# First layer of a two-layer feed-forward kernel: square and high/low split of g through the product's PSUM bank

## The chip, the cores and the metric

The kernel runs on one core of one Trainium2 chip. The metric is the device time of one execution, in microseconds (us). TensorE does the matrix products, ScalarE and VectorE the element-wise work, GpSimd a part of the attention's products, and SyncE and ScalarE issue the transfers.

## The reference

```python
def _attn_ref(r, k, v, w, u):                      # (4, 8, 768, 48) each
    for t in range(S):
        cur = np.einsum('bhd,bhe->bhde', u[None] * kt, vt)
        y[:, :, t] = np.einsum('bhd,bhde->bhe', rt, state + cur)
        state = w[None, :, :, None] * state + np.einsum('bhd,bhe->bhde', kt, vt)

def _moe_ref(x, w_in, w_out):                      # x: (3072, 384), d_ff = 2048
    r = np.maximum(x @ w_in, 0.0)
    return (r * r @ w_out).astype(np.float32)

def _moe2_ref(x, w_a, w_b, w_out):                 # d_ff = 1536
    return ((x @ w_a) * (x @ w_b) @ w_out).astype(np.float32)
```

The output is `moe2(moe(attention))`. The change concerns `r * r` in `_moe_ref` only.

## The kernel before

The 3072 tokens are worked in 6 blocks of 512 (`BLOCKS`, `BT`). Each matrix operand is held as a high part in float32r and a low part, the rest; a product is three matmuls: high by high, high by low, low by high.

**First layer.** It has `N1` = 16 steps a block, 96 in all. The text calls them steps 0 to 95 (`s = n * N1 + f`). Step s has an up-projection `up` (nine 128x512 matmuls, L614 to L616, into the PSUM bank `hid[f % 2]`, which is bank 5 or 6) and a down-projection `down` (nine matmuls: six that read `g_hi`, L630 and L631, and three that read `g_lo`, L634). TensorE's program is software-pipelined by two steps: in round s it issues up(s+2), then attention work if some is placed there, then down(s). Between up(s) and down(s) four element-wise operations make g in order:

1. `read_relu` on ScalarE (L784): positive part, `g_raw <- hid`.
2. `square` on VectorE (L1026): `g_raw <- g_raw * g_raw`.
3. `square_hi` on ScalarE (L790): `g_hi <- g_raw`, rounded to float32r; it waits for `down_done` of step s-2, whose `g_hi` half it overwrites.
4. `square_lo` on VectorE (L1031): `g_lo <- g_raw - g_hi`.

`g_raw`, `g_hi` and `g_lo` have two halves each, used in turn. up(s+2) writes the same bank as up(s), and waits for `h_read` of step s, which is the end of operation 1. Operation 1 of step s+2 overwrites `g_raw` of step s, and waits for operation 4 of step s.

**Beside it.** During blocks 0 to 4 of the first layer the attention of later tokens is worked in between, by tables of step numbers (`place`, `beside`). A unit of 128 rows has a turn (eight transposes of k and r, L493), which VectorE scales (`scale_k` L986, `scale_r` L993; `sum_diagonal` L976), scores (L523), a mask on VectorE (`copy_predicated`, L1008), and a mix (L539 with the state, L552, L562). `mix(e, s)` also issues the scores of unit e+1. Those go to the bank pair (6, 7), so bank 6 is shared with the odd steps' `hid`, and there `score` waits for `h_read` of step s+1. GpSimd makes the products of k, u and r (L422, L428), the tail (L433), the decayed state (L441) and the diagonals (L450) for each unit, all of them from SBUF to SBUF. In block 0 one weight tile a step is loaded by ScalarE's queue and split into high (ScalarE, L318) and low (VectorE, L324: SBUF, SBUF to SBUF). Steps 4, 6, 8 and 10 have a mix, and turns stand in rounds 2, 3, 5, 7, 9 and 12. In later blocks a block has four turns and four mixes and no weight split.

VectorE and ScalarE run their instructions in the order written. In round s VectorE's order is `square(s+2)`, turn or mask work, `keep_state` (L1021), `square_lo(s+2)`, later-placed scaling, the split of x (L1043), the low half of a weight tile. A turn that stands behind `square_lo` (rounds 3, 5, 7 and 9) is scaled behind it.

**Second layer.** It uses banks 5 and 6 for `x @ w_a`, banks 0 and 1 for `x @ w_b` (`prod`), and makes the product as `prod * g_raw` (L1122: PSUM, SBUF to SBUF), with its own copies L889, L892 and L1125.

Of the kernel before, what the change touches and what calls it, by code (L numbers as in the profile page):

```python
# [22 lines left out]
ACT = mybir.ActivationFunctionType  # L23
# [5 lines left out]
def attention_ffn_kernel(nc, r, k, v, w, u, w_in, w_down, w_a, w_b, w_out, out):  # L29
# [9 lines left out]
    N1, N2 = F1 // P, F2 // P  # L39
# [7 lines left out]
    STEPS1 = N1 * BLOCKS  # L47
# [35 lines left out]
    for a in range(2):  # L83
        lo, hi = a * D, (a + 1) * D
        while lo < hi:
            n = min(hi, (lo // REST + 1) * REST) - lo
# [5 lines left out]
    with ctx:  # L92
        def sb(name, shape, dt=F32):
            return ctx.enter_context(nc.sbuf_tensor(name, shape, dt))

        def sem(name):
            return ctx.enter_context(nc.semaphore(name))
# [5 lines left out]
        g_raw = sb("g_raw", [P, 2, BT])  # L103
        g_hi = sb("g_hi", [P, 2, BT], F32R)
        g_lo = sb("g_lo", [P, 2, BT], F32R)
# [54 lines left out]
        acc, hid = bank[2:5], bank[5:7]  # L160
# [52 lines left out]
        up_done, h_read, g_done = sem("up_done"), sem("h_read"), sem("g_done")  # L213
        g_hi_done, g_lo_done, down_done = sem("g_hi_done"), sem("g_lo_done"), sem("down_done")
# [4 lines left out]
        def after(eng, signal, count):  # L219
            if count > 0:  # L220
                eng.wait_ge(signal, count)
# [9 lines left out]
        def half_loaded(eng, loaded, e):  # L231
            eng.wait_ge(loaded[e // 2 % 2], (V_LOADS if loaded is v_loaded else RK_LOADS) * (e // UNITS + 1))
# [254 lines left out]
        def _(pe):  # L487
# [28 lines left out]
            def score(e):  # L516
                pe.wait_ge(k_scaled, e + 1)
                pe.wait_ge(r_scaled, e + 1)
                for g in range(PAIRS):
                    for q, i in QUARTERS:  # L520
                        rows, cols = slice(q * HP, q * HP + D), slice(i * T, (i + 1) * T)
                        to = bank[score_banks(e)[q]][cols, g * T:(g + 1) * T]
                        last = nc.tensor.matmul(to, kT_of(e)[rows, g, cols], rT[rows, e % 2, g, cols],  # L523
                                                start=True, stop=True)
                last.then_inc(scored, 1)
# [5 lines left out]
            def mix_state(e):  # L531


                pe.wait_ge(masked, e + 1)
                pe.wait_ge(state_made, kept(e - 1))
                for g in range(PAIRS):
                    for q, i in QUARTERS:
                        rows, cols = slice(q * HP, q * HP + D), slice(i * T, (i + 1) * T)
                        last = nc.tensor.matmul(y(e, g, q, i, D), state[rows, e % 2 * 2 + i, g, :],  # L539
                                                rT[rows, e % 2, g, cols], start=(g == 0), stop=False,  # L540
                                                skip_group_check=True)
                last.then_inc(state_read, 1)

            def mix_scores(e):
                if e >= 2:

                    pe.wait_ge(state_read, e - 1)
                for g in range(PAIRS):
                    for q, i in QUARTERS:
                        rows, h = slice(i * T, (i + 1) * T), 2 * g + (q ^ i)  # L550
                        v_head = v_flat(e)[rows, h * D:h * D + HP]
                        last = nc.tensor.matmul(y(e, g, q, i, HP), v_head, scores_of(e)[rows, q, g, :],  # L552
                                                start=(e < 2 and g == 0), stop=True, skip_group_check=True)
                last.then_inc(y_mixed, 1)

            def renew_state(e):
                pe.wait_ge(k_tail_made, e + 1)
                for g in range(PAIRS):
                    for q, i in QUARTERS:
                        rows, h = slice(i * T, (i + 1) * T), 2 * g + (q ^ i)  # L560
                        at = PAIRS * T + g * D
                        last = nc.tensor.matmul(bank[banks_of(e)[i]][q * HP:q * HP + D, at:at + D],  # L562
                                                k_tail[rows, e % 2, 2 * g + q, :],
                                                v_flat(e)[rows, h * D:(h + 1) * D], start=True, stop=True)
                last.then_inc(mixed, 1)

            def mix(e, s):

                half_loaded(pe, v_loaded, e)
                if e + 1 < ALL:  # L570

                    pe.wait_ge(k_scaled, e + 2)
                    pe.wait_ge(r_scaled, e + 2)
                mix_state(e)
                if e + 1 < ALL:

                    pe.wait_ge(h_read, s + 2)
                    score(e + 1)
                mix_scores(e)
                if e < LEAVING:  # L580
                    renew_state(e)
# [16 lines left out]
            def up(n, f):  # L598
                if f == 0:
                    pe.wait_ge(x_lo_made, (n + 1) * UNITS)  # L600
                if n == 0:
                    after_split(pe, f)
                after(pe, h_read, n * N1 + f - 1)
                if f % 2 and n * N1 + f - 3 in beside[MIX]:

                    e = beside[MIX][n * N1 + f - 3]
                    if e + 1 < ALL:
                        pe.wait_ge(masked, e + 2)
                q = n % 2
                to, at, w_n = weight_tile(f)  # L610
                for kt in range(KT):
                    hi = to[:, at + kt * P:at + (kt + 1) * P]
                    lo = to[:, at + w_n + kt * P:at + w_n + (kt + 1) * P]
                    nc.tensor.matmul(hid[f % 2][:, :], hi, xT[:, q, HI, kt, :], start=(kt == 0), stop=False)  # L614
                    nc.tensor.matmul(hid[f % 2][:, :], hi, xT[:, q, LO, kt, :], start=False, stop=False)  # L615
                    last = nc.tensor.matmul(hid[f % 2][:, :], lo, xT[:, q, HI, kt, :], start=False,  # L616
                                            stop=(kt == KT - 1))
                last.then_inc(up_done, 1)
# [110 lines left out]
            def up2(n, j):  # L729
                if j == 0:  # L730
                    pe.wait_ge(x_lo_made, ALL + (n + 1) * KT)
                if n == 0:
                    after_split(pe, N1 + j)
                s = STEPS1 + n * N2 + j
                q = n % 2
                to, at, w_n = weight_tile(N1 + j)
                for i in range(2):

                    pe.wait_ge((h_read, g_done)[i], s - 1)
                    dst = (hid, prod)[i][j % 2][:, :]  # L740
                    for kt in range(KT):
                        o = at + i * DM + kt * P
                        hi, lo = to[:, o:o + P], to[:, o + w_n:o + w_n + P]
                        nc.tensor.matmul(dst, hi, xT[:, q, HI, kt, :], start=(kt == 0), stop=False)  # L744
                        nc.tensor.matmul(dst, hi, xT[:, q, LO, kt, :], start=False, stop=False)  # L745
                        last = nc.tensor.matmul(dst, lo, xT[:, q, HI, kt, :], start=False,  # L746
                                                stop=(kt == KT - 1))
                    last.then_inc(up2_done, 1)
# [30 lines left out]
        def _(act):  # L779
            def read_relu(n, f):  # L780
                s = n * N1 + f
                act.wait_ge(up_done, s + 1)
                after(act, g_lo_done, s - 1)
                nc.scalar.activation(g_raw[:, f % 2, :], hid[f % 2][:, :], ACT.Relu).then_inc(h_read, 1)  # L784

            def square_hi(n, f):
                s = n * N1 + f
                act.wait_ge(g_done, s + 1)
                after(act, down_done, s - 1)
                nc.scalar.activation(g_hi[:, f % 2, :], g_raw[:, f % 2, :], ACT.Copy).then_inc(g_hi_done, 1)  # L790

            def take_y(e):
                act.wait_ge(y_mixed, e + 1)
# [125 lines left out]
        def _(dve):  # L919
# [103 lines left out]

            def square(n, f):
                dve.wait_ge(h_read, n * N1 + f + 1)
                nc.vector.tensor_tensor(g_raw[:, f % 2, :], g_raw[:, f % 2, :], g_raw[:, f % 2, :],  # L1026
                                        ALU.mult).then_inc(g_done, 1)

            def square_lo(n, f):
                dve.wait_ge(g_hi_done, n * N1 + f + 1)  # L1030
                nc.vector.tensor_tensor(g_lo[:, f % 2, :], g_raw[:, f % 2, :],  # L1031
                                        g_hi[:, f % 2, :].bitcast(F32), ALU.subtract).then_inc(g_lo_done, 1)

            def first_x_lo(e):
# [125 lines left out]
```

## Time and profile before

| | |
|---|---|
| median of 3 runs | 947.22 us (946.08 to 947.53) |
| the profiled execution | 946.35 us; its span, first to last instruction, 944.6 us |
| granted TensorE clock | 0.998, 9 tenths or more in every slice |
| TensorE busy | 927.8 us (98%) |
| VectorE, ScalarE, GpSimd busy | 384.3, 289.2, 127.8 us (41, 31, 14%) |
| chain that ended last | TensorE 93%, SyncE's queue 2%, VectorE 2%, ScalarE 1% |

How to read it: the span is one profiled execution. TensorE's busy time is the union of its matmuls, which are pipelined, and their ends are modelled. "Idle before" is the time for which an engine stood still just ahead of an instruction, with the instruction that released it. The chain is followed back from the last instruction.

### The profile page before, as it was taken

Reading aid. Unit: us, or ns where it says so; the run is one execution under the profiler, and the core shown is the slowest. Engines: PE = TensorE matmul, PEld = TensorE weight load, DVE = VectorE, ACT = ScalarE, POOL = GpSimd, SP = SyncE. Lnnn points to the kernel's source line nnn. Section 1 sums busy time; section 2 is a strip of 40 time slices with the busy share of each in tenths; the row PEclk is TensorE's granted clock in tenths of the full one; section 3 lists DMA queues with packets and bytes.
Section 4 is the critical chain, followed back from the end, with each engine's and each line's share of the span. In section 5 each row is a group of like instructions: output and inputs, shape, how many; then the busy total and the mean of one; then the engine's idle time right before and its main releaser. Section 6 shows DMA issues by size and latency. Waiting matters only on the chain.

```text
span 944.6 us, 16434 instructions
## 1 busy us (share of the span) xinstructions
PE 927.8 (98%) x7079; PEld 790.5 (84%) x7079; DVE 384.3 (41%) x552; ACT 289.2 (31%) x491; POOL 127.8 (14%) x124
## 2 busy tenths in 40 slices
PE   8999999999999999999999999999999999999997
PEld 6877888888888888888888888888888888888886
DVE  7787745544554544335552322222222222222221
ACT  3434333333233333335551222212222222222212
POOL 6355332223222231000000000000000000000000
PEclk9999999999999999999999999999999999999999
DMA  9937344304124031004330002002002002001001
GB/s 164 167 92 135 69 128 50 68 35 68 31 72 68 1 68 52 1 18 151 92 118 1 1 1 67 1 1 67 1 1 67 1 1 67 1 1 33 1 1 34
DMA packets 106167, 47.08 MB, mean 50 GB/s; under 512 B 78317, under 2 KB 104558, under 8 KB 106094
## 3 DMA queue, kind: packets, MB, share of 16 engines
q1 hardware_dynamic: 99360, 41.30, 20.0%
q10 hardware_dynamic: 6734, 4.72, 2.2%
q8 instruction: 56, 0.92, 0.4%
q14 instruction: 17, 0.14, 0.0%
HBM read 32.25 MB, written 9.44 MB: 44 GB/s over the span
## 4 chain that ended last, share of the span: by engine, by line
PE 93%; SPq 2%; DVE 2%; issue 1%; ACT 1%; DMA 0%; ACTq 0%; DVEq 0%
PE banks L745 11%; PE banks L746 11%; PE banks L744 10%; PE banks L630 7%; PE banks L631 7%; PE banks L634 7%; PE banks L614 7%; PE banks L616 6%; PE banks L615 6%; PE banks L760 5%; PE banks L759 5%; PE banks L763 5%; PE banks L493 2%; PE banks L539 1%; PE banks L552 1%; PE banks L523 1%
## 5 line engine op out<-in xcount | busy, mean ns | idle before, releaser
L1122 DVE TENSOR_TENSOR g_raw<-banks,g_raw 128x512 f32<-128x512 f32 x72 | 49.8, 692 | 284.6 <-PE banks L746 284.6
L745 PE MATMUL banks<-xT,weights 128*128 128x512 f32 x360 | 141.1, 392 | 0.0
L746 PE MATMUL banks<-xT,weights 128*128 128x512 f32 x360 | 141.0, 392 | 0.0
L744 PE MATMUL banks<-xT,weights 128*128 128x512 f32 x360 | 140.2, 389 | 0.0
L1031 DVE TENSOR_TENSOR g_lo<-g_raw,g_hi 128x512 fp32r<-128x512 f32 x96 | 72.5, 755 | 116.9 <-ACT g_hi L790 116.8
L630 PE MATMUL banks<-g_hi,weights 128*128 128x512 f32 x288 | 116.2, 404 | 0.0
L614 PE MATMUL banks<-xT,weights 128*128 128x512 f32 x288 | 112.8, 392 | 0.7 <-DVE xT L1036 0.3
L631 PE MATMUL banks<-g_hi,weights 128*128 128x512 f32 x288 | 112.3, 390 | 0.0
L616 PE MATMUL banks<-xT,weights 128*128 128x512 f32 x288 | 112.2, 389 | 0.0
L615 PE MATMUL banks<-xT,weights 128*128 128x512 f32 x288 | 112.1, 389 | 0.0
L790 ACT ACTIVATE g_hi<-g_raw 128x512 fp32r<-128x512 f32 x96 | 60.7, 633 | 157.5 <-PE banks L634 132.0
L1026 DVE TENSOR_TENSOR g_raw<-g_raw 128x512 f32<-128x512 f32 x96 | 78.2, 815 | 70.3 <-ACT g_raw L784 70.3
L889 ACT ACTIVATE g_raw<-banks 128x512 f32<-128x512 f32 x72 | 43.1, 598 | 174.1 <-PE banks L746 174.1
L892 ACT ACTIVATE g_hi<-g_raw 128x512 fp32r<-128x512 f32 x72 | 45.5, 632 | 161.9 <-DVE g_raw L1122 161.9
L784 ACT ACTIVATE g_raw<-banks 128x512 f32<-128x512 f32 x96 | 57.3, 597 | 93.6 <-PE banks L616 92.6
L760 PE MATMUL banks<-weights,g_hi 128*128 128x384 f32 x240 | 81.6, 340 | 0.0
L634 PE MATMUL banks<-g_lo,weights 128*128 128x512 f32 x288 | 80.9, 389 | 0.0
L759 PE MATMUL banks<-weights,g_hi 128*128 128x384 f32 x240 | 80.6, 336 | 0.0
L746 PEld LDWEIGHTS banks<-xT,weights 128*128 128x128 f32 x360 | 67.6, 188 | 14.4
L744 PEld LDWEIGHTS banks<-xT,weights 128*128 128x128 f32 x360 | 67.6, 188 | 12.8
L745 PEld LDWEIGHTS banks<-xT,weights 128*128 128x128 f32 x360 | 67.5, 188 | 12.7
L1125 DVE TENSOR_TENSOR g_lo<-g_raw,g_hi 128x512 fp32r<-128x512 f32 x72 | 49.8, 692 | 50.3 <-ACT g_hi L892 50.3
(116 smaller groups left out, 1254.4 us busy)
## 6 DMA issues: line engine op xcount, KB each, us to landing
rkv<-in_v SPq DMA_DIRECT2D x24, 192.0 KB, 5.0
x_dram<-x SPq DMA_DIRECT2D x6, 768.0 KB, 3.6
xT<-x_dram SPq DMA_DIRECT2D x6, 768.0 KB, 4.9
result<-x SPq DMA_DIRECT2D x20, 192.0 KB, 3.0
xT<-y_pad SPq DMA_DIRECT2D x22, 144.0 KB, 2.8
stage<-in_moe_w_out SPq DMA_DIRECT2D x16, 192.0 KB, 3.1
rkv<-in_k SPq DMA_DIRECT2D x12, 192.0 KB, 4.0
rkv<-in_k SPq DMA_DIRECT2D x24, 96.0 KB, 3.9
```

What stands on the lines that cost most here:

```text
L614: nc.tensor.matmul(hid[f % 2][:, :], hi, xT[:, q, HI, kt, :], start=(kt == 0), stop=False)
L615: nc.tensor.matmul(hid[f % 2][:, :], hi, xT[:, q, LO, kt, :], start=False, stop=False)
L616: last = nc.tensor.matmul(hid[f % 2][:, :], lo, xT[:, q, HI, kt, :], start=False, stop=(kt == KT - 1))
L630: nc.tensor.matmul(acc[m][:, :], hi(m), g_hi[:, f % 2, :], start=(f == 0), stop=False)
L631: nc.tensor.matmul(acc[m][:, :], lo(m), g_hi[:, f % 2, :], start=False, stop=False)
L634: last = nc.tensor.matmul(acc[m][:, :], hi(m), g_lo[:, f % 2, :], start=False, stop=(f == N1 - 1))
L744: nc.tensor.matmul(dst, hi, xT[:, q, HI, kt, :], start=(kt == 0), stop=False)
L745: nc.tensor.matmul(dst, hi, xT[:, q, LO, kt, :], start=False, stop=False)
L746: last = nc.tensor.matmul(dst, lo, xT[:, q, HI, kt, :], start=False, stop=(kt == KT - 1))
L759: nc.tensor.matmul(acc2[b][:, 0:DM], p_hi, hi, start=(j == 0), stop=False)
L760: nc.tensor.matmul(acc2[b][:, 0:DM], p_hi, lo, start=False, stop=False)
L1026: nc.vector.tensor_tensor(g_raw[:, f % 2, :], g_raw[:, f % 2, :], g_raw[:, f % 2, :], ALU.mult).then_inc(g_done, 1)
```

## The change

`square` keeps the positive part in `g_raw` and multiplies it by the bank, whose negative entries meet a zero; the product is written over the bank. `square_hi` and `square_lo` read the bank in place of `g_raw`. So the bank is held until operation 4 is done: `up` and `score` wait for `g_lo_done` where they waited for `h_read` (for the same step), and the first uses of the bank in the second layer likewise. `g_raw` is free once the square is done, so `read_relu` waits for `g_done` where it waited for `g_lo_done`. No instruction is added, removed or put in another place on any engine; operands and waits differ.

```diff
@@ mix
                 if e + 1 < ALL:
-                    pe.wait_ge(h_read, s + 2)
+                    pe.wait_ge(g_lo_done, s + 2)
                     score(e + 1)
@@ up
-                after(pe, h_read, n * N1 + f - 1)
+                after(pe, g_lo_done, n * N1 + f - 1)
@@ up2
-                    pe.wait_ge((h_read, g_done)[i], s - 1)
+                    pe.wait_ge((g_lo_done if s < STEPS1 + 2 else h_read, g_done)[i], s - 1)
@@ read_relu
-                after(act, g_lo_done, s - 1)
+                after(act, g_done, s - 1)
                 nc.scalar.activation(g_raw[:, f % 2, :], hid[f % 2][:, :], ACT.Relu).then_inc(h_read, 1)
@@ square_hi
-                nc.scalar.activation(g_hi[:, f % 2, :], g_raw[:, f % 2, :], ACT.Copy).then_inc(g_hi_done, 1)
+                nc.scalar.activation(g_hi[:, f % 2, :], hid[f % 2][:, :], ACT.Copy).then_inc(g_hi_done, 1)
@@ square
-                nc.vector.tensor_tensor(g_raw[:, f % 2, :], g_raw[:, f % 2, :], g_raw[:, f % 2, :],
+                nc.vector.tensor_tensor(hid[f % 2][:, :], hid[f % 2][:, :], g_raw[:, f % 2, :],
                                         ALU.mult).then_inc(g_done, 1)
@@ square_lo
-                nc.vector.tensor_tensor(g_lo[:, f % 2, :], g_raw[:, f % 2, :],
+                nc.vector.tensor_tensor(g_lo[:, f % 2, :], hid[f % 2][:, :],
                                         g_hi[:, f % 2, :].bitcast(F32), ALU.subtract).then_inc(g_lo_done, 1)
```

## Rows read from the trace of the kernel before

**Rows 1.** Busy TensorE by stretch: start:end, length, busy (instructions), clock, DMA share, GB/s.
```profile
30.00:110.00 80.00, 75.50 (x855) 1.00 0.69 128
110.00:400.00 290.00, 290.00 (x3087) 1.00 0.26 52
```

**Rows 2.** Timeline of TensorE: start us, us, engine, line, operation [idle before].
```profile
54.18 1.06 PE L493 MATMUL banks<-ident,rkv 128*112 128x128 f32 x8 [1.56 <-DVE scores L1008]
...
68.97 0.66 PE L539 MATMUL banks<-rT,state 48*48 48x64 f32 x32 [0.47 <-issue]
...
76.66 0.62 PE L634 MATMUL banks<-g_lo,weights 128*128 128x512 f32 x2
77.12 1.03 PE L493 MATMUL banks<-ident,rkv 128*112 128x128 f32 x8
77.91 0.48 PE L614 MATMUL banks<-xT,weights 128*128 128x512 f32 x1
...
81.23 0.28 PE L539 MATMUL banks<-rT,state 48*48 48x64 f32 x5 [1.01 <-DVE kT L986]
...
90.61 0.50 PE L614 MATMUL banks<-xT,weights 128*128 128x512 f32 x1 [0.21 <-DVE weights L324]
...
93.96 0.34 PE L539 MATMUL banks<-rT,state 48*48 48x64 f32 x9 [0.98 <-DVE kT L986]
```

**Rows 3.** Lines of VectorE: duration ns min/median/max, first and last start, forms.
```profile
L1026 DVE TENSOR_TENSOR g_raw<-g_raw x96: 677/693/1504, 33.2 to 482.9; 128x512 f32<-128x512 f32 x96
L1031 DVE TENSOR_TENSOR g_lo<-g_raw,g_hi x96: 691/693/1830, 34.6 to 484.6; 128x512 fp32r<-128x512 f32 x96
L993 DVE TENSOR_TENSOR rT<-banks,pow_up x24: 679/681/692, 10.5 to 377.9; 112x512 f32<-112x512 f32 x24
L1122 DVE TENSOR_TENSOR g_raw<-banks,g_raw x72: 691/692/692, 492.3 to 933.4; 128x512 f32<-128x512 f32 x72
```

**Rows 4.** Timeline of VectorE ahead of the first pause, at 54.18.
```profile
48.45 1.73 DVE L1031 TENSOR_TENSOR g_lo<-g_raw,g_hi 128x512 fp32r<-128x512 f32 x1 [0.54 <-ACT g_hi L790]
...
51.78 1.50 DVE L1026 TENSOR_TENSOR g_raw<-g_raw 128x512 f32<-128x512 f32 x1
```

**Rows 5.** Timelines of GpSimd, VectorE, ScalarE ahead of the pause at 81.23.
```profile
74.92 1.28 POOL L428 TENSOR_TENSOR rku<-rku,rkv 128x384 f32<-128x384 f32 x1
76.16 1.72 POOL L433 TENSOR_TENSOR k_tail<-rkv,tail_pow 128x384 f32<-128x384 f32 x1
...
75.24 1.77 DVE L324 TENSOR_TENSOR weights<-stage,weights 128x768 fp32r<-128x768 f32 x1
76.94 1.49 DVE L1026 TENSOR_TENSOR g_raw<-g_raw 128x512 f32<-128x512 f32 x1
...
80.34 0.68 DVE L993 TENSOR_TENSOR rT<-banks,pow_up 112x512 f32<-112x512 f32 x1
...
78.46 0.63 ACT L790 ACTIVATE g_hi<-g_raw 128x512 fp32r<-128x512 f32 x1 [2.59 <-DVE g_raw L1026]
```

**Rows 6.** Timeline of the first step's g, and the first matmul of up(2).
```profile
33.15 0.69 DVE L1026 TENSOR_TENSOR g_raw<-g_raw 128x512 f32<-128x512 f32 x1 [0.35 <-ACT g_raw L784]
33.91 0.63 ACT L790 ACTIVATE g_hi<-g_raw 128x512 fp32r<-128x512 f32 x1 [0.80 <-DVE g_raw L1026]
34.36 0.39 PE L614 MATMUL banks<-xT,weights 128*128 128x512 f32 x1
...
34.58 0.69 DVE L1031 TENSOR_TENSOR g_lo<-g_raw,g_hi 128x512 fp32r<-128x512 f32 x1 [0.74 <-ACT g_hi L790]
```

**Rows 7.** Timeline: low part of g, and the bank's next writer, at two places.
```profile
131.99 0.69 DVE L1031 TENSOR_TENSOR g_lo<-g_raw,g_hi 128x512 fp32r<-128x512 f32 x1 [1.44 <-ACT g_hi L790]
...
133.68 0.30 PE L523 MATMUL banks<-rT,kT 48*64 48x64 f32 x8
...
428.92 0.69 DVE L1031 TENSOR_TENSOR g_lo<-g_raw,g_hi 128x512 fp32r<-128x512 f32 x1 [2.84 <-ACT g_hi L790]
...
430.68 0.39 PE L614 MATMUL banks<-xT,weights 128*128 128x512 f32 x1
```

## The prediction

> **What bounds the kernel now.** I read the busy time by stretch first. From 110 to 400 us TensorE is busy for all of 290 us [rows 1], so there only a new wait of TensorE, or slower matmuls, can move the time. From 30 to 110 us it is busy for 75.5 of 80 us [rows 1]. That is the only place in the first layer with anything to win, and the weight splits of block 0 lie there. The second view is TensorE's timeline in that stretch. It shows five pauses worth a row: 1.56 us before the turn at 54.18, 0.47 before the mix at 68.97, 1.01 before the mix at 81.23, 0.21 before up(12) at 90.61 and 0.98 before the mix at 93.96 [rows 2]. All but the second are put down to VectorE: to the mask, the scaling of k and r, a weight split. The second has the releaser "issue", but stands at the same place of the program as the third. These pauses are counted from the modelled end of the matmul before, and two unpaused followers start ahead of such an end: a turn at 77.12 where the last down matmul ends at 77.28 (0.16 early), and up(10) at 77.91 where the turn ends at 78.15 (0.24 early) [rows 2]. A pause that goes is worth that more at the first and the fourth.
>
> The third view tells why VectorE is late. The square and the low part, both of whose inputs lie in SBUF, have a median of 693 ns but reach 1504 and 1830 ns; the scaling from a bank (one input in PSUM) spans 679 to 692 ns in 24 cases, and the second layer's product from a bank 691 to 692 in 72 [rows 3]. The long ones stand beside GpSimd: its L428 runs from 74.92 to 76.20, VectorE's weight split starts at 75.24 and takes 1.77 us; GpSimd's L433 runs from 76.16 to 77.88, the square starts at 76.94 and ends at 78.43, some 0.55 us behind it [rows 5]. They take turns. The reader is to see that an instruction of VectorE with two SBUF inputs is held while GpSimd reads, and one with a bank among its inputs is not.
>
> **The change, part by part.**
>
> *Square from bank and SBUF to the bank.* One SBUF input is left, so I expect 0.69 us in every case, the bank-reading product's time [rows 3]. No row shows VectorE writing a bank. The nearest bounds are the 0.68 us of a scaling that reads one [rows 3], and 1.50, today's longest square [rows 3]; I take 0.69, since it is the same arithmetic on the same size with the same inputs as L1122.
>
> A rule speaks against this. The Trainium skill, page "VectorE: DVE Perf Modes", section "The TRN2 errata — SBUF-src ops pay a fixed extra latency per instruction", gives VectorE 58 cycles plus the size from SBUF, and 120 plus the size from PSUM: by it both the square and the low part would get about 65 ns longer (an estimate from that page's cycles at its 0.96 GHz), and the gain forecast below would be near 3.1 us instead of 3.5 (0.13 more for the two at step 0, about 0.1 at each of three pauses). The rows disagree with it: 691 ns at the shortest from SBUF (L1031) against 691 from a bank (L1122) [rows 3]. The sum goes by the rows.
>
> *Low part from the bank.* Likewise 0.69 us, never more. *High part from the bank.* ScalarE takes 0.63 us for it now [rows 6]; a few hundredths either way change nothing, so it is costed at nothing.
>
> *What VectorE's saved time gives back.* First pause: ahead of the mask stand a low part of 1.73 and a square of 1.50 us [rows 4]. At 0.69 each they save 1.04 + 0.81 = 1.85 us, against 1.56 + 0.16 = 1.72 needed. Some of the 1.04 may go to the weight split that stands between, which keeps its two SBUF inputs and will meet GpSimd; the rest still carries nearly all, so I take 1.72. Third pause: the high part of step 9 at 78.46 waited for the square [rows 5]. Without the late square it waits for down(7), which ends at 77.28 [rows 2]: about 1.1 us earlier, as are the low part, the scaling of k and the scaling of r behind it (its last ends at 81.02 [rows 5], TensorE follows at 81.23 [rows 2]). That covers 1.01. The second pause is the same pattern with a smaller pause, and is covered. The fourth and fifth come after a low part, a split of x and a weight split in a row, all shorter or earlier by what GpSimd no longer takes; I take 0.21 + 0.24 = 0.45, and 0.98. Sum: 1.72 + 0.47 + 1.01 + 0.45 + 0.98 = **4.6 us** off TensorE's path. TensorE is the bound everywhere else, so it reaches the end.
>
> *GpSimd* also gets its turns back; it is waited for only through VectorE's masks, and counts for nothing of its own.
>
> *The bank is held longer.* What is queued behind the new wait on TensorE is everything, down(s) included. At step 0 it costs: up(2) starts at 34.36 today, and the low part of step 0 ends at 34.58 + 0.69 = 35.27 [rows 6]. A start of TensorE follows VectorE's end by 0.21 (81.02 to 81.23), so it comes at 35.48: **1.1 us** lost, once. Bounds: 0.9 without the handover, 1.3 with a slower start. The chain ahead of it (square, high, low) has no slack: each starts under 0.1 us behind the one before [rows 6].
>
> In all later steps the low part is done before its bank is wanted. Its high part waits for down(s-2) to end, and up(s+2) comes a whole round later. The smallest margin among them is step 81's, where the low part ends at 429.61 and up(83) starts at 430.68: 1.07 us [rows 7]. The others in the part where TensorE never pauses are wider. Step 1, close behind the stall of step 0, gains that stall's 1.1 us as margin. The scores of a mix want bank 6 sooner: the low part of step 19 ends at 132.68 and the scores start at 133.68, 1.0 us [rows 7]; the 15 mixes from step 14 on have that same margin, and the four before have more. With 0.21 for the handover 0.8 is left. So these waits cost nothing, and would from the point where high and low parts together grow by 0.8 us.
>
> *The relaxed wait of `read_relu`* is hidden by up(s), which now waits for the same low part: nothing.
>
> **The sum.** 4.6 - 1.1 = 3.5 us less. The profiled execution goes from 946.35 to 942.85 and its span from 944.6 to 941.1. The median of the runs shown is 0.87 above that execution's time, so the forecast for it is 947.22 - 3.5 = **943.7**. About 0.2% (1.9 us) is what a measurement of this kernel can tell from no change.
>
> **The rivals.**
>
> *Half of it comes.* The weight splits still meet GpSimd, and once TensorE runs ahead the next thing is late: the third pause wins 1.1 us against the 1.01 needed, so 0.1 us is left there. If half of the 4.6 returns, the gain is 2.3 - 1.1 = 1.2 us: 946.0. For it: margins are that thin where the scaling is waited for, three of the five places. Against: what is behind the low part is paced by TensorE's own down(s-2), so it moves with it.
>
> *The contention stays.* If a square with one SBUF input is still held up by GpSimd (for instance through its write), only the 1.1 us of step 0 remains: 948.3, no change by the bound. Against it stand the 96 rows of L993 and L1122, though none of them writes a bank, and those of L1122 have no GpSimd beside them. The Trainium skill, page "SBUF — State Buffer", section "Who interferes with whom", says that a VectorE instruction with at most one SBUF input (outside the 2-port modes) doesn't contend with GpSimd: by that rule the contention goes, and the agreement of the rows of L993 with it lowers this rival's chance.
>
> *Slower: TensorE's matmuls are held by VectorE's writes to PSUM.* TensorE writes the other bank meanwhile. 96 squares of 0.69 us are 66 us of writes beside matmuls. If the matmuls lose a share x of that, the price is 66x; from x = 0.08 (5.4 us) the kernel is over 1.9 us slower than before, and at x = 0.15 the time is 943.7 + 9.9 = 953.6. Against it: reads of banks by both engines run beside the fully busy TensorE of 110 to 400 us [rows 1]. For it: no row shows such a write.
>
> **How the numbers follow.** Forecast as worked out: 0.72 (its own range 942.3 to 945.0, from the pauses' bounds and the runs' spread of 1.45 us). Half: 0.13. Contention stays: 0.08. Slower: 0.07. The range runs from 942.3 to 946.6: the forecast and the half are in, the other two, 0.15, out. Faster by over 0.2% (under 945.3): 0.70 of the forecast and 0.07 of the other cases, where somewhat more than half comes back, make 0.77. Within 0.2%: 0.16. Slower: 0.07.
>
> **What would show it.** Right: L1026 and L1031 at 0.68 to 0.70 us in all 96 cases; a pause of 1.1 us before up(2) near 35.4 with the low part as releaser; the five pauses gone or under 0.2 us; TensorE's matmuls still 0.39 us; no wait of TensorE on the low part after 40 us. Wrong: squares still up to 1.5 us beside GpSimd (second rival), pauses that stay at the mixes with the scaling as releaser (first), matmuls longer than 0.39 us in 110 to 400 us, or a busy time there under 290 of 290 us for the same work (third).

## The result and the profile after

The changed kernel takes 942.75 us (median of 6 runs, 942.36 to 943.59) against 946.14 us for the kernel before in the same series (6 runs, the three of the table above among them): a ratio of 0.9962 with a 95% interval of 0.995 to 0.9975, 3.4 us less. The three runs shown ahead of the prediction had a median of 947.22 us, 1.1 us above what twice as many gave. The span of the profiled execution went from 944.6 to 941.2 us. The difference is small, under 0.4% of the time, but the two sets of six runs don't overlap (945.69 to 947.53 before).

The busy time by stretch, in the columns of [rows 1] with all engines (TensorE, its weight loads, VectorE, ScalarE, GpSimd), first before and then after:

```profile
30.00:110.00 80.00, 75.50 (x855) 61.65 (x856) 63.58 (x77) 31.69 (x52) 40.10 (x30) 1.00 0.69 128
```

```profile
30.00:110.00 80.00, 78.12 (x870) 64.57 (x871) 55.39 (x78) 32.38 (x53) 35.19 (x30) 1.00 0.67 128
110.00:400.00 290.00, 289.91 (x3119) 240.79 (x3117) 132.36 (x206) 92.94 (x162) 66.35 (x67) 1.00 0.26 52
```

TensorE is 2.6 us busier in the same 80 us, VectorE 8.2 and GpSimd 4.9 us less busy. From 110 to 400 us TensorE has no pause over 0.09 us, as before.

The changed lines of VectorE and ScalarE (duration ns minimum/median/maximum), which answer to [rows 3]:

```profile
L1027 DVE TENSOR_TENSOR banks<-banks,g_raw x96: 683/700/700, 33.0 to 479.4; 128x512 f32<-128x512 f32 x96
L1032 DVE TENSOR_TENSOR g_lo<-banks,g_hi x96: 690/692/694, 34.8 to 481.2; 128x512 fp32r<-128x512 f32 x96
L790 ACT ACTIVATE g_hi<-banks x96: 597/599/616, 34.1 to 480.5; 128x512 fp32r<-128x512 f32 x96
```

No square and no low part is long any more: 1504 and 1830 ns have become 700 and 694. TensorE's waits from 30 to 110 us (line waited for, us in total, times, longest), before:

```profile
PE banks L539 <- DVE kT L986: 2.0, 2, 1.0
PE banks L493 <- DVE scores L1008: 1.6, 1, 1.6
PE banks L539 <- issue: 0.5, 1, 0.5
PE banks L614 <- DVE xT L1036: 0.3, 1, 0.3
PE banks L614 <- DVE weights L324: 0.2, 1, 0.2
```

And after:

```profile
PE banks L614 <- DVE g_lo L1032: 1.2, 1, 1.2
PE banks L539 <- issue: 0.7, 1, 0.7
PE banks L614 <- DVE xT L1037: 0.3, 1, 0.3
```

Four of the five pauses of [rows 2] are gone, one is left (0.66 us before the mix at 91.09), and up(2) has its new wait. The same two in the timeline after:

```profile
35.59 0.47 PE L614 MATMUL banks<-xT,weights 128*128 128x512 f32 x1 [1.22 <-DVE g_lo L1032]
...
91.09 0.32 PE L539 MATMUL banks<-rT,state 48*48 48x64 f32 x7 [0.66 <-issue]
```

**A ruler.** The start-up ahead of up(0) differs from one execution to the next (up(0) starts between 29.59 and 31.07 us in the twelve profiled executions, 30.14 before and 29.97 with the full change), so I compare the executions from up(0) on. The table is worked out from the timelines: the start of the first matmul of up(0), up(2), up(16) and up(80), and the end of the last matmul, each from the one before, in us. Each row is one execution.

| kernel | up(0) to up(2) | up(2) to up(16) | up(16) to up(80) | up(80) to the end | sum |
|---|---|---|---|---|---|
| before | 4.22 | 77.37 | 306.71 | 519.09 | 907.39 |
| full change | 5.62 | 72.69 | 306.71 | 519.09 | 904.11 |
| new waits alone | 5.43 | 77.55 | 306.71 | 519.08 | 908.77 |
| only the square reads the bank | 4.20 | 73.69 | 306.71 | 519.09 | 903.69 |
| full change, square from two SBUF inputs | 5.83 | 73.93 | 306.72 | 519.08 | 905.56 |
| full change, step 0 in SBUF | 4.20 | 73.55 | 306.71 | 519.09 | 903.55 |
| the same, x splits in round 11 | 4.22 | 72.22 | 306.72 | 519.08 | 902.24 |
| steps 0 and 1 in SBUF, x splits in round 11 | 4.25 | 72.12 | 306.72 | 519.08 | 902.17 |
| only the square reads the bank, x splits in round 11 | 4.35 | 72.68 | 306.72 | 519.08 | 902.83 |
| full change, x splits in round 11 | 6.28 | 73.57 | 306.71 | 519.09 | 905.65 |
| full change, one extra subtraction a step | 5.72 | 71.96 | 306.71 | 519.09 | 903.48 |
| full change, two extra subtractions a step | 5.30 | 72.66 | 312.79 | 523.54 | 914.29 |

The third and fourth stretch agree to 0.01 us in every kernel but the last, so all that the change does lies in the first two: 1.40 us lost at the start, 4.68 won in block 0.

The first two stretches are not as steady. The kernels with extra subtractions have them from block 1 on only, so up to up(16) they run the program of the full change. The three executions of it took 5.30 to 5.72 and 71.96 to 72.69 us there. The 0.7 us in block 0 are the pause near 91 us, which one of the three (one extra subtraction) doesn't have: there r, an input of GpSimd's L428 (L430 in that kernel), landed later, the two engines met later, and the x split took 0.55 us in place of 1.28:

```profile
85.64 0.55 DVE L1053 TENSOR_TENSOR xT<-xT 128x384 fp32r<-128x384 f32 x1
...
85.78 1.28 POOL L430 TENSOR_TENSOR rku<-rku,rkv 128x384 f32<-128x384 f32 x1 [0.44 <-DMA rkv<-in_r]
```

So a difference of up to 0.7 us between two single executions in these stretches needs its pauses beside it before it says anything.

### The profile page after: what moved, and what is told of

The parts are those of the page before. It is cut to its first block, busy times and chain, and to the rows that moved or that the text cites. A ratio compares the mean times of both kernels' runs of the same rounds, so it can differ in the third digit from the quotient of the medians.

```text
span 941.2 us, 16434 instructions
## 1 busy us (share of the span) xinstructions
PE 924.8 (98%) x7079; PEld 788.7 (84%) x7079; DVE 364.2 (39%) x552; ACT 285.9 (30%) x491; POOL 120.0 (13%) x124
## 4 chain that ended last, share of the span: by engine, by line
PE 96%; SPq 2%; DMA 0%; ACT 0%; issue 0%; ACTq 0%; DVE 0%
PE banks L745 11%; PE banks L746 11%; PE banks L744 11%; PE banks L630 7%; PE banks L631 7%; PE banks L634 7%; PE banks L614 7%; PE banks L616 7%; PE banks L615 7%; PE banks L760 5%; PE banks L759 5%; PE banks L763 5%; PE banks L493 2%; PE banks L539 1%; PE banks L552 1%; PE banks L523 1%
## 5 line engine op out<-in xcount | busy, mean ns | idle before, releaser
L1032 DVE TENSOR_TENSOR g_lo<-banks,g_hi 128x512 fp32r<-128x512 f32 x96 | 66.4, 692 | 129.1 <-ACT g_hi L790 129.1
L790 ACT ACTIVATE g_hi<-banks 128x512 fp32r<-128x512 f32 x96 | 57.6, 600 | 153.5 <-PE banks L634 146.8
L1027 DVE TENSOR_TENSOR banks<-banks,g_raw 128x512 f32<-128x512 f32 x96 | 66.9, 697 | 76.4 <-ACT g_raw L784 76.1
L892 ACT ACTIVATE g_hi<-g_raw 128x512 fp32r<-128x512 f32 x72 | 45.5, 632 | 161.9 <-DVE g_raw L1123 161.9
L1126 DVE TENSOR_TENSOR g_lo<-g_raw,g_hi 128x512 fp32r<-128x512 f32 x72 | 49.9, 692 | 50.3 <-ACT g_hi L892 50.3
```

Of the source, the lines that this page charges most:

```text
L1027: nc.vector.tensor_tensor(hid[f % 2][:, :], hid[f % 2][:, :], g_raw[:, f % 2, :], ALU.mult).then_inc(g_done, 1)
```

## The experiments

**1. The new waits alone.** The kernel before, with g still made in `g_raw`.

```diff
-                    pe.wait_ge(h_read, s + 2)
+                    pe.wait_ge(g_lo_done, s + 2)
...
-                after(pe, h_read, n * N1 + f - 1)
+                after(pe, g_lo_done, n * N1 + f - 1)
...
-                    pe.wait_ge((h_read, g_done)[i], s - 1)
+                    pe.wait_ge((g_lo_done if s < STEPS1 + 2 else h_read, g_done)[i], s - 1)
```

> The kernel before with the new waits alone: up and the scores wait for the low part, but g is still made in g_raw, so the square and the low part keep two SBUF inputs. Theory (the bank held longer costs once, at step 0; the gain is VectorE no longer held by GpSimd): 1.1 to 1.4 us slower than before, the five pauses near 54, 69, 81, 91 and 94 us still there, a new one of 1.2 us before up(2). Rival (the pauses went because of the other order in which the waits release work, not because of the operands): about 3 us faster, like the full change.

Measured: 947.38 us, ratio 1.0016 [1.0007, 1.0024], 1.4 to 1.5 us slower. Waits in TensorE's timeline of this kernel:

```profile
35.02 0.47 PE L614 MATMUL banks<-xT,weights 128*128 128x512 f32 x1 [1.07 <-DVE g_lo L1031]
55.05 1.06 PE L493 MATMUL banks<-ident,rkv 128*112 128x128 f32 x8 [1.69 <-DVE scores L1008]
69.84 0.66 PE L539 MATMUL banks<-rT,state 48*48 48x64 f32 x32 [0.47 <-issue]
82.11 0.66 PE L539 MATMUL banks<-rT,state 48*48 48x64 f32 x32 [1.05 <-DVE kT L986]
...
94.80 0.66 PE L539 MATMUL banks<-rT,state 48*48 48x64 f32 x32 [1.00 <-DVE kT L986]
```

Four of the five old pauses are there and the new one beside them. The small fifth, 0.21 us before up(12), isn't listed by itself, but its round, up(11) to up(12), still takes 5.27 us (5.33 before, 4.87 with the full change). up(2) to up(16) is 77.55 us as against 77.37. So the waits bring nothing and cost 1.2 us at up(2). The rival, that the order of release makes the gain, is out.

**2. Only the square reads the bank,** and the bank is held until the square is done.

```diff
-                nc.vector.tensor_tensor(g_raw[:, f % 2, :], g_raw[:, f % 2, :], g_raw[:, f % 2, :],
+                nc.vector.tensor_tensor(g_raw[:, f % 2, :], hid[f % 2][:, :], g_raw[:, f % 2, :],
...
-                    pe.wait_ge(h_read, s + 2)
+                    pe.wait_ge(g_done, s + 2)
...
-                after(pe, h_read, n * N1 + f - 1)
+                after(pe, g_done, n * N1 + f - 1)
...
-                    pe.wait_ge((h_read, g_done)[i], s - 1)
+                    pe.wait_ge((g_done if s < STEPS1 + 2 else h_read, g_done)[i], s - 1)
```

> The square alone reads the bank and writes g_raw in SBUF; high and low part still read g_raw, and the bank is held only until the square is done. Theory: squares all at 0.69 to 0.70 us, low parts still up to 1.8 us; no stall at step 0, since the square of step 0 ends 0.5 us before up(2) starts; of the 4.7 us of pauses the ones at 54, 69 and 81 mostly go, those behind long low parts in part: 2.5 to 4 us faster than before. Rival (the low part's contention is what matters): under 1.5 us faster.

Measured: 942.48 us, ratio 0.9959 [0.9947, 0.9971], 3.9 us faster by it. VectorE's two lines in this kernel:

```profile
L1026 DVE TENSOR_TENSOR g_raw<-banks,g_raw x96: 676/691/693, 33.0 to 479.0; 128x512 f32<-128x512 f32 x96
L1031 DVE TENSOR_TENSOR g_lo<-g_raw,g_hi x96: 680/693/1206, 34.7 to 480.8; 128x512 fp32r<-128x512 f32 x96
```

Against the full change: the low parts, still with two SBUF inputs, leave 0.59 us before the turn at 52.98 and 0.95 before the mix at 90.59, and block 0 is 1.0 us longer (73.69 against 72.69; 0.76 of it is up(5) to up(6), with that turn). But nothing is lost at step 0 (4.20 against 5.62). A change of one operand is thus as fast as the full one (903.69 against 904.11 us from up(0) on; 942.48 against 942.75 in the medians, with runs that overlap).

**3. The square from two SBUF inputs, written to the bank;** the rest as in the full change.

```diff
-                nc.vector.tensor_tensor(hid[f % 2][:, :], hid[f % 2][:, :], g_raw[:, f % 2, :],
+                nc.vector.tensor_tensor(hid[f % 2][:, :], g_raw[:, f % 2, :], g_raw[:, f % 2, :],
```

> The full change, but the square multiplies g_raw by itself (two SBUF inputs) and writes the bank. Theory (inputs decide, not the output): squares up to 1.5 us beside GpSimd, as before, low parts all at 0.69; the pauses come back in part and the step 0 stall stays: 0.5 us slower to 1.5 us faster than the kernel before, so 2 to 4 us slower than the full change. Rival (writing the bank instead of SBUF frees the square): the same time as the full change, 942.8.

Measured: 944.16 us, ratio 0.9978 [0.997, 0.9987].

```profile
L1027 DVE TENSOR_TENSOR banks<-g_raw x96: 689/700/1518, 33.3 to 480.6; 128x512 f32<-128x512 f32 x96
```

The squares are long again, up to 1518 ns, though they write the same bank: the inputs decide and the output doesn't. Block 0 takes 73.93 us, 1.24 more than in the full change. My "2 to 4 us slower than the full change" was too much; it is 1.4 us in the timed runs, and 1.8 us under the kernel before, where I had said at most 1.5. The two operand edits overlap. Each alone wins 3.4 to 3.7 us of block 0 and both together 4.7, as would follow if a pause ends once VectorE is early enough, whichever instruction got shorter (argued from the sums, not followed pause by pause).

**4. Step 0 makes its g in SBUF;** `g_of` gives the half of `g_raw` for step 0 and the bank otherwise.

```diff
-                after(pe, g_lo_done, n * N1 + f - 1)
+                if n == 0 and f == 2:
+                    pe.wait_ge(h_read, 1)
+                else:
+                    after(pe, g_lo_done, n * N1 + f - 1)
...
-                after(act, g_done, s - 1)
+                after(act, g_lo_done if s == 2 else g_done, s - 1)
```

> The full change, but step 0 makes its g in g_raw, so up(2) waits only for the positive part of step 0 to be read, as before. Theory: the pause of 1.2 us before up(2) goes and nothing takes its place: 1.2 us less than the full change, 941.5, and a span of 939.9. Rival (a later wait absorbs it, for example the mask before the turn of round 3): the same time as the full change.

Measured: 941.27 us, ratio 0.9948 [0.9937, 0.996], 1.5 us under the full change by the medians. The profiled execution shows where the wait went: up(0) to up(2) is back at 4.20 us, and up(3) now waits for step 1, whose low part is wanted right behind:

```profile
38.49 0.47 PE L620 MATMUL banks<-xT,weights 128*128 128x512 f32 x1 [0.34 <-DVE g_lo L1038]
```

In that execution the sum from up(0) on is only 0.6 us under the full change's. So the gain is there, with a part of it given back: 0.38 us from up(2) to up(3) and 0.12 in the next round, and 0.35 from up(5) to up(6) (6.08 us against 5.73), where the turn of round 3 stands. The turn keeps its share also in experiments 5 and 6 (6.04 and 6.02 us), so the rival, that a later wait absorbs it, holds for some 0.3 of the 1.4 us.

**5. The same, with the x splits of the first two units in round 11.** The pause that the full change left stands behind this stretch of VectorE, ScalarE and GpSimd (full change):

```profile
84.75 1.28 DVE L1044 TENSOR_TENSOR xT<-xT 128x384 fp32r<-128x384 f32 x1
85.95 1.77 DVE L324 TENSOR_TENSOR weights<-stage,weights 128x768 fp32r<-128x768 f32 x1
87.64 0.68 DVE L1027 TENSOR_TENSOR banks<-banks,g_raw 128x512 f32<-128x512 f32 x1
...
86.18 0.60 ACT L784 ACTIVATE g_raw<-banks 128x512 f32<-128x512 f32 x1 [0.92 <-PE banks L616]
...
84.59 1.02 POOL L428 TENSOR_TENSOR rku<-rku,rkv 128x384 f32<-128x384 f32 x1
85.57 1.34 POOL L433 TENSOR_TENSOR k_tail<-rkv,tail_pow 128x384 f32<-128x384 f32 x1
```

The positive part was ready at 86.78, but the square starts at 87.64. An x split (0.55 us when alone) is held by L428 until 85.61 and a weight split (0.95 alone) by L433 until 86.91, both with two SBUF inputs, which the change doesn't touch. In the execution shown beside the ruler the x split took 0.55 us and this pause was absent, which bears the reading out, and shows that the pause can also go without the move below.

```diff
-    place(1, [2, 3, 5, 7], [1, 2, 3], [4, 6, 8, 10], [8, 9, 12, 12])
+    place(1, [2, 3, 5, 7], [1, 2, 3], [4, 6, 8, 10], [11, 11, 12, 12])
```

> As the run with step 0 in SBUF, and the high/low split of x for the first two units of block 1 moved from rounds 8 and 9 to round 11, away from the weight split that meets GpSimd before the mix at 91 us. Theory: the last pause of 0.65 us before that mix goes: 0.6 us less than with step 0 alone, 1.8 us less than the full change, about 940.9. Rival (the weight split alone still makes the square late): no difference from step 0 alone. Second rival: the x splits now crowd rounds 11 and 12 and open a new pause there.

Measured: 940.52 us, ratio 0.9939 [0.9926, 0.9951], the lowest median of the study. The 0.75 us under experiment 4 are not clear of the noise: five runs of 939.81 to 941.21 against five of 940.29 to 942.12. Its waits of TensorE from 30 to 110 us are one line, the start of up(0):

```profile
PE banks L620 <- DVE xT L1043: 0.8, 1, 0.8
```

**6. Steps 0 and 1 in SBUF, and the splits in round 11.** As 4 and 5, with `f in (2, 3)` and `s in (2, 3)` in the conditions.

> Steps 0 and 1 make their g in g_raw (up(2) and up(3) wait for the positive part only), and the x splits of the first two units stand in round 11. With step 0 alone in SBUF, up(3) was seen to wait 0.3 us for the low part of step 1. Theory: that wait goes too; up(0) to up(2) 4.2 us, up(2) to up(16) at or under 72.3 us, no pause of TensorE over 0.2 us from up(0) on; 940.3, the same as with step 0 and the splits within what the measurement can tell. Rival: the square of step 1, again with two SBUF inputs, makes something later late.

Measured: 941.21 us, ratio 0.9942 [0.993, 0.9953]; 902.17 us from up(0) on, against 902.24. No pause after up(0) exceeds 0.12 us. The two are equal within what can be told; the median is 0.9 us over my 940.3, and the kernel before is at 946.71 in this series (945.99 in that of experiments 1 to 4), so the ratio is the better measure.

**7. Only the square reads the bank, with the splits in round 11.**

> Only the square reads the bank and it writes g_raw, as in that earlier run (up(2) to up(16) 73.69 us with pauses of 0.58 at the turn of 53 us and 0.95 at the mix of 91), with the x splits moved to round 11. Theory: the move takes the 0.95 away and leaves the 0.58: 941.6. Rival (the low parts that GpSimd still holds keep the mix's pause): 942.4, no difference from the earlier run.

Measured: 942.19 us, ratio 0.9957 [0.9945, 0.9969]. In the profile the pause of 0.95 us is gone and the 0.58 stays, as expected, and the sum from up(0) on falls by 0.86 us. The timed ratio doesn't tell it from experiment 2, and the median lies nearer to the rival's 942.4 than to my 941.6.

**8. The full change with the splits in round 11 and nothing else.**

> The full change with the x splits moved to round 11 and nothing else. Theory: the stall of 1.2 us before up(2) stays, the pause of 0.65 us at the mix of 91 us goes: up(2) to up(16) from 72.7 to 72.1 us, 942.1. Rival (that pause was set by the weight split, whatever stands before it): 942.75, the pause still there.

Measured: 942.68 us, ratio 0.9958 [0.9945, 0.997]: inconclusive as a time. The profiled execution was the slowest of its six (944.63 us). The pause at the mix is gone in it, as in the three other kernels with the move, but the start of block 0 is longer than in the full change (6.28 us against 5.62, and 5.80 against 4.21 from up(2) to up(3)). The start on VectorE, ScalarE and TensorE:

```profile
32.91 0.96 DVE L324 TENSOR_TENSOR weights<-stage,weights 128x768 fp32r<-128x768 f32 x1 [2.34 <-ACT weights L318]
...
35.60 0.69 DVE L1032 TENSOR_TENSOR g_lo<-banks,g_hi 128x512 fp32r<-128x512 f32 x1 [0.66 <-ACT g_hi L790]
...
32.03 0.85 ACT L318 ACTIVATE weights<-stage 128x768 fp32r<-128x768 f32 x1 [2.75 <-DMA stage<-in_moe_w_out]
...
36.44 0.47 PE L614 MATMUL banks<-xT,weights 128*128 128x512 f32 x1 [1.92 <-DVE g_lo L1032]
...
38.15 0.63 PE L616 MATMUL banks<-xT,weights 128*128 128x512 f32 x1
```

A weight tile landed late, VectorE's in-order split of it stood ahead of the square of step 0, and up(2) waited 1.92 us. In experiment 4's profile the same split ran as late (32.92), yet up(2) came on time, since there it didn't wait for the low part. The wait at step 0 thus ties TensorE to a transfer: in the six profiled executions in which up(2) waits for the low part, up(0) to up(2) takes 5.30 to 6.28 us, against 4.20 to 4.35 in the other six. What followed it is told in the last section.

**9 and 10. The margin of the low part.** One, then two extra subtractions into a spare tile ahead of each low part from block 1 on; they delay the low part and leave out nothing.

```diff
+                if n > 0:
+                    for _ in range(1):
+                        after(dve, spare_done, spares_made[0])
+                        nc.vector.tensor_tensor(spare[:, :], hid[f % 2][:, :],
+                                                g_hi[:, f % 2, :].bitcast(F32), ALU.subtract).then_inc(spare_done, 1)
+                        spares_made[0] += 1
                 nc.vector.tensor_tensor(g_lo[:, f % 2, :], hid[f % 2][:, :],
```

> The full change with one extra subtraction (same inputs, written to a spare tile, 0.69 us, about 0.6 to 0.75 us of VectorE's time) before each low part from block 1 on. Theory: the low part has 0.8 us of margin to the scores of the mixes and more to up, so nothing moves: within 1 us of the full change. Rival (the waits on the low part are already tight or the bank is released later than the profile tells): 80 steps by up to 0.7 us, some 10 to 50 us slower.

> Two extra subtractions before each low part from block 1 on, 1.3 to 1.5 us. Theory: past the margin of 0.8 us at the 15 mixes from step 14 on, by 0.5 to 0.7 us each, and at the one narrow step in the last block by about 0.5: 8 to 11 us slower than the full change, with the scores (L523) waiting for the low part in the trace. Up-projections elsewhere keep a margin. Rival (margin smaller, waits at every up): over 30 us slower. Rival (margin larger): no change.

Measured with one: 943.01 us, ratio 0.9968 [0.9959, 0.9977], nothing lost, and 306.71 us from up(16) to up(80) to the hundredth. (Block 0 is 0.7 us shorter than in the full change's execution for the reason told beside the ruler, not because of the subtractions.) With two: 953.54 us, ratio 1.0073 [1.006, 1.0087], 10.8 us over the full change. A mix of this kernel on both engines:

```profile
128.62 1.42 DVE L1038 TENSOR_TENSOR spare<-banks,g_hi 128x512 f32<-128x512 f32 x2 [0.87 <-ACT g_hi L792]
129.95 0.68 DVE L1041 TENSOR_TENSOR g_lo<-banks,g_hi 128x512 fp32r<-128x512 f32 x1
...
129.86 0.66 PE L541 MATMUL banks<-rT,state 48*48 48x64 f32 x32
130.69 0.69 PE L525 MATMUL banks<-rT,kT 48*64 48x64 f32 x32 [0.16 <-DVE g_lo L1041]
```

The low part starts 1.33 us behind the first subtraction, and the scores wait for its end at 130.63. Compared round by round with the full change, 14 rounds between up(20) and up(73) are 0.37 to 0.54 us longer, and none of the others there. They are those of the mixes of steps 18 to 70; the fifteenth, of step 14, waits for step 15, which has no extra subtraction. So the margin at the mixes was 1.33 less about 0.4, 0.9 us. The other 4.4 us lie behind up(80), where I had expected 0.5. Between up(86) and up(88) a low part follows two subtractions and a weight split of 1.35 us, and VectorE together with the high part that it waits for (0.66 us idle) becomes the pace: its low parts start at 440.83 and 445.38, 4.55 us apart, where TensorE's round takes 4.08. That makes 0.47 us in each of two rounds. Most of the rest stands at the end of the layer, in waits for g of 0.77 us before up(94), at 481.20, and of 0.45 and 0.40 us at 492.14 and 494.19 in the last down-projection.

## Why the prediction was right

The forecast was 3.5 us less; measured were 3.4 in the medians of the same series and 3.4 in the span. The forecast's level, 943.7, was 0.95 too high because it hung on the median of three runs. The difference was forecast within 0.1 us. That it fits so closely is in part luck: from up(0) on it is 3.3 us (907.39 to 904.11), and errors of 0.3 to 0.6 us in single terms cancel, as told below.

*What bounds the kernel.* Confirmed: outside up(0) to up(16) no kernel of this study with the margin kept differs by over 0.01 us.

*Square and low part never held by GpSimd.* Confirmed: 683 to 700 and 690 to 694 ns in 96 cases each. That it is the number of SBUF inputs is shown by experiments 2 and 3, where the line with two of them is long and the other isn't. The 65 ns more from PSUM, an estimate from the cycles in the Trainium skill (page "VectorE: DVE Perf Modes", section "The TRN2 errata — SBUF-src ops pay a fixed extra latency per instruction"), aren't there: 692 ns from the bank, 693 from SBUF. The output in PSUM, which no row had shown, costs 8 ns (a median of 700 against 692). The high part, costed at nothing, became 33 ns shorter (599 ns from the bank, 632 before).

*The pauses: 4.6 us.* Measured 4.68 from up(2) to up(16), but made up otherwise. The start of each up from the one before, in us, in the rounds that differ:

| up(s) to up(s+1), s | stands there | before | after | won | forecast |
|---|---|---|---|---|---|
| 2 | behind the stall | 4.08 | 4.20 | -0.12 | 0 |
| 5 | pause at 54.18 | 7.47 | 5.73 | 1.74 | 1.72 |
| 8 | pause at 68.97 | 6.84 | 6.30 | 0.54 | 0.47 |
| 10 | pause at 81.23 | 7.37 | 6.29 | 1.08 | 1.01 |
| 11 | pause at 90.61 | 5.33 | 4.87 | 0.46 | 0.45 |
| 12 | pause at 93.96 | 7.42 | 7.01 | 0.41 | 0.98 |
| 13 | pause of 0.12 at 102.51 | 4.48 | 4.08 | 0.40 | 0 |
| 14 | no pause listed | 5.14 | 4.99 | 0.15 | 0 |

The first four went as worked out. The fifth was forecast to go with 0.98 and gave 0.41, with 0.66 left: I had written that the x split and the weight split ahead of it would be "shorter or earlier", and these two, with two SBUF inputs, met GpSimd as before. The sum holds since rounds 13 and 14, where I had counted nothing, gave 0.55; the small pause of 0.12 us there cost 0.40 from start to start, since followers run ahead of a modelled end there too. In the execution in which the x split didn't meet GpSimd, round 12 took 6.29 us: the pause was gone and block 0 was 5.4 us under the kernel before. So a part of this term hangs on when a transfer lands.

*The stall of step 0: 1.1 us.* The mechanism was right and the size low. The stretch grew by 1.40 us, over my bound of 1.3. I took the chain square, high part, low part as it stood in the trace of before. After, ScalarE started the high part 0.43 us behind the square's end (33.70 to 34.13), not 0.07, since the issue of a weight tile's three transfers stands between on its queue and took longer in this execution (to 34.08, 1.70 us, against 1.34 before); TensorE's first matmul behind a pause is slower too (0.47 us, its follower 0.31 behind it in place of 0.23). Experiment 1 gave 1.21 for the same stall, and the six executions that have it 1.08 to 2.06, so 1.1 was the lower end of what it costs.

*Later waits cost nothing.* Confirmed, with a margin measured at 0.9 us at the mixes, where I had 0.8: the handover there was 0.06 us (130.63 to 130.69), not 0.21.

*The rivals.* "The contention stays" is out by the durations. "Half of it comes" is out by the ruler. "TensorE held by VectorE's writes to PSUM" is out: 96 writes of 0.70 us stand beside matmuls, and up(16) to up(80) is 306.71 us with and without them.

## What to carry to other kernels

Where VectorE and GpSimd work at once, look at the spread of a line's durations, not its mean: here the lines with two SBUF inputs reached over double their median (1504 and 1830 of 693 ns) while held, and one input taken from a PSUM bank ended that at a cost of 8 ns or none. Change the operand that gives the gain and hold the bank no longer than it needs: here the square's operand alone gave as much as the whole change, and the longer hold cost 1.1 to 2.1 us where the pipeline starts and has no slack. What is left of such a meeting can hang on a transfer, so one profiled execution isn't enough to call a pause gone or kept. Before making a matmul wait for a later operation, measure each place's margin, the first steps and the places that share the bank above all.

## What was not expected of the hardware

After the pause of 1.92 us in experiment 8 (with another of 1.17 us 6 us earlier) TensorE ran at its lower level. Its busy time, granted clock, DMA share and GB/s by stretch, in that execution:

```profile
29.00:36.40 7.40, 4.36 (x18) 1.00 0.91 168
36.40:37.30 0.90, 0.86 (x4) 0.89 1.19 219
37.30:40.20 2.90, 2.90 (x8) 0.50 1.32 185
40.20:42.00 1.80, 1.80 (x8) 0.91 1.22 226
```

A granted 0.50 is 1.2 GHz. The matmuls take 0.63 us and follow each other by 0.43, against 0.39 and 0.23, and up(2) to up(3) took 5.80 us where the full change's profile has 4.21: 1.6 us lost behind a wait of 1.9. The pauses of 1.22 us (full change) and of 1.45 (experiment 3) at the same place left the clock at 1.00. One trace shows this, and nothing here tells which of pause and history decides. That execution's mean granted clock was 0.996. The timed runs hint that it isn't rare, nor tied to this change: of the 49 runs of the kernel before in the three series of experiments five have a mean granted clock of 0.996, and they take 947.27 to 948.85 us, the other 44 at most 947.36; in experiment 7, where the bank is held for the square only, the two runs at 0.996 and 0.995 are the two slowest (943.54 and 944.09 us). The six runs of the full change have 0.998 or 0.999. These runs have no trace, so that they too met the lower level early on is not shown.
